# Grouping the second layer's matmuls behind the Strassen-like products of the first: a new order within a step

**Trace summary.** How to read it: one execution, slowest core, us unless ns; L and a number is a source line. 1 busy time by engine, 2 the same in 40 slices (tenths; PEclk the granted TensorE clock), 3 DMA queues, 4 the chain that set the end, 5 groups by cost and what they waited for, 6 DMA issues and landing times.

```text
span 1270.1 us, 23822 instructions
## 1 busy us (share of the span) xinstructions
PE 1256.7 (99%) x9762; PEld 1133.1 (89%) x9762; DVE 784.3 (62%) x1364; ACT 456.8 (36%) x922; POOL 127.8 (10%) x129
## 2 busy tenths in 40 slices
PE   7999999999999999999999999999999999999998
PEld 7999887888888888988988888999998998999987
DVE  6666657667667577567567657327865665656661
ACT  4733213334334334333333333226533333333330
POOL 3900186000000000000000001340000000000000
PEclk9999999999999999999999999999999999999999
DMA  9126467754654654664654647845110110111001
GB/s 356 61 75 224 128 236 280 263 222 174 240 184 174 256 195 163 242 224 168 219 211 175 218 156 269 306 167 204 47 62 26 54 70 17 62 36 42 34 17 58
DMA packets 48940, 200.58 MB, mean 158 GB/s; under 512 B 4048, under 2 KB 10192, under 8 KB 40400
## 3 DMA queue, kind: packets, MB, share of 16 engines
q1 hardware_dynamic: 44096, 189.82, 40.8%
q10 hardware_dynamic: 4752, 9.44, 1.9%
HBM read 161.50 MB, written 37.75 MB: 157 GB/s over the span
## 4 chain that ended last, share of the span: by engine, by line
PE 97%; DVE 2%; ACT 1%; issue 0%; DMA 0%; SPq 0%; DVEq 0%; ACTq 0%
PE ps L602 23%; PE ps L603 23%; PE ps L604 23%; PE ps L754 8%; PE ps L755 7%; PE ps L756 7%; PE ps L650 3%; PE ps L640 1%; PE ps L616 1%; DVE ln_sum L1263 0%; PE ps L682 0%; PE ps L683 0%; DMA k_sb<-in_kk 0%; DVE ln_sum L1323 0%; DVE xc L1330 0%
## 5 line engine op out<-in xcount | busy, mean ns | idle before, releaser
L602 PE MATMUL ps<-hh,w2h 128*128 128x512 f32 (+1 forms) x528 | 195.9, 371 | 0.0
L603 PE MATMUL ps<-hl,w2h 128*128 128x512 f32 (+1 forms) x528 | 193.8, 367 | 0.0
L604 PE MATMUL ps<-hh,w2l 128*128 128x512 f32 (+1 forms) x528 | 192.1, 364 | 0.0
L1385 DVE TENSOR_TENSOR sum_sb<-ps,snap_sb 128x256 f32<-128x256 f32 x56 | 23.8, 424 | 170.9 <-PE ps L756 170.9
L754 PE MATMUL ps<-xnh,wq 128*128 128x256 f32 x448 | 126.3, 282 | 0.7 <-DVE xnl L1348 0.7
L755 PE MATMUL ps<-xnl,wq 128*128 128x256 f32 x448 | 126.7, 283 | 0.0
L756 PE MATMUL ps<-xnh,wq 128*128 128x256 f32 x448 | 126.7, 283 | 0.0
L604 PEld LDWEIGHTS ps<-hh,w2l 128*128 128x128 f32 x528 | 99.7, 189 | 17.0
L1147 ACT ACTIVATE h_pad<-ps 128x576 f32<-128x576 f32 x64 | 41.7, 652 | 198.8 <-PE ps L604 198.7
L603 PE MATMUL ps<-wol,gh 128*128 128x512 f32 x288 | 112.4, 390 | 0.0
L604 PE MATMUL ps<-woh,gl 128*128 128x512 f32 x288 | 112.4, 390 | 0.0
(11 more groups left out here) (147 smaller groups left out, 3086.0 us busy)
## 6 DMA issues: line engine op xcount, KB each, us to landing
wq<-wq_scratch SPq DMA_DIRECT2D x56, 1792.0 KB, 7.1
qv_sb<-in_qv SPq DMA_DIRECT2D x34, 512.0 KB, 3.6
y_raw<-x_scratch SPq DMA_DIRECT2D x8, 1152.0 KB, 5.8
out<-o_sb SPq DMA_DIRECT2D x36, 256.0 KB, 2.0
k_sb<-in_kk SPq DMA_DIRECT2D x34, 256.0 KB, 4.3
w_raw<-in_w SPq DMA_DIRECT2D x8, 1024.0 KB, 12.1
x_scratch<-x_cur ACTq DMA_DIRECT2D x5, 1024.0 KB, 6.1
stage_raw<-in_w SPq DMA_DIRECT2D x16, 256.0 KB, 4.2
```

The lines of the kernel that those rows point to most:

```text
L602: nc.tensor.matmul(o, wh, xh, start=first, stop=False)
L603: nc.tensor.matmul(o, wh, xl, start=False, stop=False)
L604: return nc.tensor.matmul(o, wl, xh, start=False, stop=last)
L1385: nc.vector.tensor_tensor(sum_22, ps_five, snap_v, ALU.add).then_inc(two_added, 1)
```

**Starting point.**

| what | value |
|---|---|
| median of 3 runs | 1272.12 us (1272.11 to 1273.08) |
| the profiled execution's own time | 1271.87 us |
| its span | 1270.1 us |
| PE busy | 1256.7 us, 99% |
| VectorE (DVE) busy | 784.3 us, 62% |
| ScalarE (ACT) busy | 456.8 us, 36% |
| share of the chain that ended last: PE, DVE, ACT | 97%, 2%, 1% |
| PE's idle time before L754, a product's first matmul, with weights `wq` and tokens `xnh` | 0.7 us in 448 |
| the same with tokens `th` | 0.5 us in 336 |
| granted clock of PE | 9 in every slice |

**Reference program.**

```python
scores = scale * np.matmul(q_c, k_c.transpose(0, 1, 2, 4, 3))   # chunks of 64 tokens
attn = softmax(scores); x = np.matmul(attn, v_c)                # -> (8, 576, 512)
xn = (x - mu) / np.sqrt(var + 1e-06) * g_ln
x = x + np.maximum(xn @ w_ch1, 0.0) @ w_ch2                     # 512 -> 2048 -> 512
h = np.maximum(x @ w_in, 0.0)                                   # 512 -> 1024
...
return (h * gate @ w_out).astype(np.float32)                    # gate: sigmoid of a 3-tap convolution of h
```

**Patch.** The halves of the second layer become two whole tiles a quad, both of the quad before. The order of a quad was 1, half, 6, half, 7 5 2 4, half, 3, half; it becomes 1 5 6, two halves, 7 2 4, two halves, 3. The token blocks are numbered by the products' new order, so that T1 (used by product 5) is rounded second.

```diff
-    xn_blocks = [("B11", ...), ("T2", square[:, 3, :]), ("T3", square[:, 2, :]), ("T1", xc[:, TWO[0], RIGHT]),
+    xn_blocks = [("B11", ...), ("T1", xc[:, TWO[0], RIGHT]), ("T2", square[:, 3, :]), ("T3", square[:, 2, :]),
...
-                    at_, low, ds = ((n - 2, 1, (2, 3)), (n - 1, 0, (0, 1)), (n - 1, 0, (2, 3)), (n - 1, 1, (0, 1)))[part_]
-                    if at_ >= 0:
-                        down_half(at_, low, ds)
+                    low, ds = ((0, (0, 1)), (0, (2, 3)), (1, (0, 1)), (1, (2, 3)))[part_]
+                    down_half(n - 1, low, ds)
...
                 product(n, ps_run, A11, 0, True, p1_done)
+                if n:
+                    pe.wait_ge(last_added, n)
+                product(n, ps_five, S1, 1, True, None)
+                pe.wait_ge(snap_one_done, n + 1)
+                product(n, ps_run, S2, 2, False, p6_done)
                 downs(n, 0)
-                pe.wait_ge(snap_one_done, n + 1)
-                product(n, ps_run, S2, 1, False, p6_done)
                 downs(n, 1)
...
                 pe.wait_ge(snap_u_done, n + 1)
-                product(n, ps_run, S3, 2, False, p7_done)
-                if n:
-                    pe.wait_ge(last_added, n)
-                product(n, ps_five, S1, 3, True, None)
+                product(n, ps_run, S3, 3, False, p7_done)
                 product(n, ps_two, A12, 4, False, p2_done)
                 pe.wait_ge(snap_v_done, n + 1)
                 product(n, ps_run, A22, 5, False, p4_done)
...
                 downs(n, 2)
+                downs(n, 3)
                 pe.wait_ge(two_added, 2 * n + 2)
                 product(n, ps_five, S4, 6, False, p3_done)
-                downs(n, 3)
...
-            down_half(n - 2, 1, (2, 3))
...
-                    act.wait_ge((p1_done, p6_done, p7_done, p2_done, p2_done, p4_done, p3_done)[i], QUADS * m)
+                    act.wait_ge((p1_done, p6_done, p6_done, p7_done, p2_done, p4_done, p3_done)[i], QUADS * m)
```

More of the change, by code:

```diff
@@ L268, in build @@
     LEFT, RIGHT = HALVES
-    xn_blocks = [("B11", xc[:, TWO[0], LEFT]), ("T2", square[:, 3, :]), ("T3", square[:, 2, :]), ("T1", xc[:, TWO[0], RIGHT]),
+    xn_blocks = [("B11", xc[:, TWO[0], LEFT]), ("T1", xc[:, TWO[0], RIGHT]), ("T2", square[:, 3, :]), ("T3", square[:, 2, :]),
                  ("B21", xc[:, TWO[1], LEFT]), ("T4", square[:, 1, :]), ("B22", xc[:, TWO[1], RIGHT])]
@@ L276, in of_block @@
     def of_block(i, xn, t):
-        return (xn[:, TWO[0], LEFT], t[:, 1, :, :], t[:, 2, :, :], t[:, 0, :, :], xn[:, TWO[1], LEFT],
+        return (xn[:, TWO[0], LEFT], t[:, 0, :, :], t[:, 1, :, :], t[:, 2, :, :], xn[:, TWO[1], LEFT],
                 xn[:, TWO[0], RIGHT], xn[:, TWO[1], RIGHT])[i]
@@ L1334, in make_blocks @@
                 m = c - FIRST_QUADS
-                b11, t2, t3, t1, b21, t4, b22 = (raw_block(i) for i in range(SEVEN))
+                b11, t1, t2, t3, b21, t4, b22 = (raw_block(i) for i in range(SEVEN))
                 b12 = t1
```

**Predicted.** The prediction took TensorE's stream, busy for 1256.7 of 1270.1 us, as the bound. Its sum was 1272 + 12 (chunk ends) + 6 (special quads) + 5 (plain quads) - 1 (fewer changes) = 1294 us; it forecast 1292, range 1278 to 1303.

**Outcome.** The edit cost 3.1% of the run time.

The changed kernel took 1312.22 us, the median of four runs (1310.18 to 1313.58), against 1272.11 us; the ratio is 1.0314, with a 95% interval from 1.0296 to 1.0332. The direction was forecast; the size, 40 us, is twice the 20 us of the prediction, and the time lies outside its range.

A forecast was written before the change was run, and what follows sets the result against it.

The forecast's parts named there:

- The work is the same, and only new waits can matter; changing between the two streams costs nothing: TensorE's stream: same work, no visible cost of changing streams, fewer changes save 1 or 2 us at most; only waits matter.
- At a chunk's end the low part of T1 comes 2.0 us late: Product 5 at six chunk ends: VectorE makes T1's low part after the sum, T2 and T4; 2.0 us each, 12 us.
- the three tight waits: Plain quads: product 5 for the sum, products 6 and 4 for their copies; fit or miss by 0.1 to 0.2 us, 5 us.
- A reciprocal, an extra rounding and a maximum delay something by 0.3 to 0.5 us each: Quads with one of these behind the sum: copy or first half 0.3 to 0.5 us late, some 1 us a chunk, 6 us.
- Single waits and the clock: One-off waits and a lower granted clock on TensorE: the prediction's sum has no term for either.
- The strongest way to the other side: Plain waits all fit, an earlier sum hides chunk ends, fewer stream changes give back about 4 us: 1268 us; faster by over 0.2%: 0.1.

**Why the prediction had the direction right and half the size.**

The cause of the 40 us: with products 5 and 6 directly behind product 1, TensorE comes to them 0.7 and 1.4 us behind the product 3 of the quad before, and in a chunk's last quads VectorE and ScalarE, whose order of work was not changed, are not ready by then. Product 5 waits for VectorE's sum of that product 3 (`sum_12`) and, in a new chunk, for the token block T1; product 6 waits for ScalarE's copy of product 1's result. With 1.39 us of the second layer put back between products 1 and 5 of all but a chunk's second quad, and its two tiles taken in the other order, the kernel took 1280.9 us instead of 1312.2. With only the order of the other two engines altered it took 1286.0 us.

What each place costs by the spacing of TensorE's matmuls in the changed kernel:

| place | loss |
|---|---|
| first product on T1 in a new chunk, six times 1.98 us | 11.9 us |
| sixth quad, product 6 behind the exponential, five times 1.74 us | 8.7 us |
| seventh quad, product 5 for a sum behind the squares, six times 1.06 us | 6.4 us |
| seventh quad, product 6 behind a rounding, six times 0.41 us | 2.5 us |
| eighth quad, first half behind a reciprocal, six times 0.41 us | 2.5 us |
| once each: two halves for the residual of the chunk before the quads (1.27 and 0.94 us), a half of the second layer behind the last quad (1.58 us) | 3.8 us |
| two stretches at a lower clock, 1.6 us each | 3.1 us |
| all other quads, 0.05 to 0.2 us each (estimate from their intervals) | 2 us |

Together 40.9 us; the profiled spans differ by 41.7. The prediction's terms made 22 us (12 + 6 + 5 - 1), of which it forecast 20. Step by step:

- *The work is the same, and only new waits can matter; changing between the two streams costs nothing.* Right: PE's share of the chain fell from 97% to 89%, and most quads of the last chunk took 10.55 to 10.58 us, as before (10.56). The 1 us that the prediction took off for fewer changes is not seen.
- *At a chunk's end the low part of T1 comes 2.0 us late, six times, 12 us.* Right in cause and size: 11.9 us. Making T2 ahead of the chunk's last sum brought the loss to 0.65 us each.
- *In a plain quad the three tight waits cost 0.1 to 0.2 us, 5 us in all.* Too much: 0.05 us in most, some 2 us in all. Copies and sums do fit behind a single product of 0.71 us when their engine is free.
- *A reciprocal, an extra rounding and a maximum delay something by 0.3 to 0.5 us each, about 1 us a chunk, 6 us.* This is the step that failed: these quads cost 3.6 us a chunk (1.74 + 1.06 + 0.41 + 0.41), 20 us. The rounding and the reciprocal were sized rightly, at 0.41 us each. The maximum was taken as a delay of some tenths; but ScalarE has an exponential that waits for that maximum ahead of the relu and the copy for product 6, so the copy starts at 682.17 us although its product was through at 680.23. With the exponential put behind the copy that wait is gone (9.4 us of waits for the copy became 1.5, and the kernel took 1307.5 us). And the sum of product 3 was taken to start 0.05 us after the product in every quad, as in the quad that was read; in the sixth it stands behind 2.2 us of squares, and the seventh quad's product 5 waits for it. With the squares moved the wait for the sum is gone (1306.3 us).
- *Single waits and the clock* were put at nothing. The residual and the end of the last quad cost 3.8 us, two stretches at a lower clock 3.1 us. After a wait of 2 us at a chunk's end the granted clock was 0.56 over 3.5 us in two of six cases, and 512-column matmuls stood 0.43 us apart instead of 0.23. Where that wait was cut to 0.65 us or less no such stretch is seen.
- *The strongest way to the other side*, an earlier sum that hides the chunk ends and 4 us given back, did not come about. Nothing was given back.

The two waits of the step that failed could have been read before: the trace of the kernel before has both late makers around its sixth quad, hidden by the halves that stood between the products. The exponential and the copy on ScalarE, and the squares and the sum on VectorE:

```profile
648.95 0.63 ACT L934 ACTIVATE prob<-prob 128x512 f32<-128x512 f32 x1 [1.53 <-DVE prob L1212]
...
649.80 0.35 ACT L1028 COPY snap_sb<-ps 128x256 f32<-128x256 f32 x1
```

```profile
658.52 1.49 DVE L1263 TENSOR_TENSOR ln_sum<-ln_sum,square 128x512 f32<-128x512 f32 x2
659.93 0.42 DVE L1403 TENSOR_TENSOR sum_sb<-ps,snap_sb 128x256 f32<-128x256 f32 x1
```

There the copy ends 3.0 us after the product 3 ahead of it is through (at 647.13), and the sum 2.2 us after its own product 3 (at 658.14). The new order wants them about 1.3 and 0.55 us after it, so these rows give some 1.7 us for each, an estimate; 1.74 and 1.06 us were measured.

The Trainium skill, page "PSUM — Partial Sum Buffer", section "Engine vs sequencer instructions", states that "ScalarE/VectorE/GpSimdE queues are strict FIFO". The trace agrees: ScalarE stood idle for 2.93 us before the exponential with a copy behind it whose product ended 1.1 us before the exponential began.

**What to carry to other kernels.**

When products are moved in a stream that never waits, measure the distance to each operand's maker in the fullest stage, not in the plain one, and follow it through the queue of every engine on the way: what counts is what stands ahead of the maker there, and what that in turn waits for. If the distance shrinks, the other engines' order has to be changed along with it; here three moves on VectorE and ScalarE were worth 26 us, and one half put between two products, with its tiles in the other order, 31. A wait of a fraction of a microsecond can be added up as it is, but one of 2 us may also cost clock, so look at the granted clock behind it.

**What the runs showed of the hardware.**

A single gap of about 2 us in a stream that was otherwise busy at 99% could be followed by a lower clock, and not each time: in the profiled executions it was so at two of six chunk ends in the changed kernel, and at four of six with the exponential or the squares moved, with the gap at 1.98 us in all three. The slow stretch started after TensorE had resumed (0.90 over 321.0 to 322.5 us, 0.56 over 322.5 to 326.0) and cost some 1.6 us. Gaps of 1.74 us in the sixth quads were not followed by one. That makes the time of such a kernel spread: the run of the changed kernel with a mean clock of 1.000 took 1310.2 us, the three with 0.997 to 0.999 took 1312.2 to 1313.6. Over all runs, the mean clock was below 1.000 in eleven of the twelve that kept the gap of 1.98 us, and 1.000 in all twelve of the kernels in which it was cut to 0.65 us or less. Why one end is followed by it and another isn't was not tried. The Trainium skill, page "TensorE: Matmul & The Clock Gate", section "What's actually happening", tells of two levels, 1.2 and 2.4 GHz, granted by how busy TensorE was. The trace agrees with two levels: nearly all 512-column matmuls stand either 0.43 or 0.23 us apart, and 0.56 is the mean of a stretch that is mostly slow.
